# Key sums of linear attention as fp32 products with the features stationary

### What does this kernel compute?

```python
def phi(x):
    proj = np.einsum('bhsd,df->bhsf', x, w_phi)                    # 64 -> 128 features
    proj = proj - np.max(np.abs(proj), axis=-1, keepdims=True)
    return np.concatenate([np.exp(proj), np.exp(-proj)], axis=-1)  # 256 features
q_p, k_p = phi(q), phi(k)
kv = np.einsum('bhsf,bhsd->bhfd', k_p, v)       # key sums, 256 x 64 a head
z = np.sum(k_p, axis=2)                         # the 65th column of the key sums
num = np.einsum('bhsf,bhfd->bhsd', q_p, kv)
den = np.einsum('bhsf,bhf->bhs', q_p, z)[..., None] + 1e-06
x = num / den                                   # regrouped to 4608 x 512
# twice: logits = x @ w_gate (+ a bias in the first layer), the best of 8 experts per token,
# x = gate * (relu(x @ w1[e]) @ w2[e])           512 -> 1024 -> 512; the second also by a sigmoid gate
```

### What does the change do?

- Key sums: the exponentials of the keys, in fp32 and unsplit, are stationary (128 positions x 64 features), and the values with their column of ones move (65 columns). 40 products a pair, all in one place, give the sums with features on partitions. The shared tile is multiplied once per head, with the other head's values as zeros.
- The splits on GpSimd and VectorE, the second set of exponentials on ScalarE, the shared tile's step and the spread go.
- Gate columns: ScalarE evicts the sums twice, once for the numerators and once two heads side by side; two transposes, an eviction, two products with the gate weights (zeros for the other head) and an eviction of 16 columns a half follow.
- Loads of the values wait for the key sums, not for the split. An unused block keeps later tiles in their place. Loads of some registers in the layers are given bounds.

```diff
-            kp = sb("kp", [P, 9, 2 * FEAT], c=a)
-            kh = sb("kh", [P, 9, 2 * FEAT], f32r, c=a)
-            kl = sb("kl", [P, 9, 2 * FEAT], f32r, c=a)
-            vh = sb("vh", [P, 9, VP], f32r, c=a)
-            vl = sb("vl", [P, 9, DH], f32r, c=a)
-            kvt = sb("kvt", [VW, 4 * FEAT], c=a)
+            kp = sb("kp", [P, 2, CT, 2 * FEAT], c=a)
+            sb("apart", [P, ROOM], c=a)
+            kvc = sb("kvc", [P, 2 * P], c=a)
+            kvt = sb("kvt", [P, 2 * FEAT], c=a)
             kvs = sb("kvs", [P, 2, 2, NW], c=a)
-            msel = sb("msel", [VW, H, XW], c=a)
+            wgd = sb("wgd", [P, PPB, 2, E], c=a)
...
-            vs = [sb(f"vs{n}", [P, 9, VW], c=a) for n in range(3)]
+            vs = [sb(f"vs{n}", [P, 10, VW], c=a) for n in range(3)]
...
-                    eng.wait_ge(s_vs, i - 2)
+                    eng.wait_ge(s_kv, i - 2)
...
-                    tail = vs[r][:, 8, 0:DH] if dst is vs else tl[r][:, 0 if dst is ks else 1, :]
+                        tail = vs[r][:, 8 + t, 0:DH] if dst is vs else tl[r][:, 0 if dst is ks else 1, :]
...
-            def split_v(i):
-
-                r = i % 3
-                eng.wait_ge(s_load[r], loaded(i))
-                if i:
-                    eng.wait_ge(s_kv, 2 * i)
-                eng.tensor_copy(vh[:, :, 0:VW], vs[r][:, :, :]).then_inc(s_vh, 1)
-                eng.wait_ge(s_vh, i + 1)
-                eng.tensor_tensor(vl[:, :, :], vs[r][:, :, 0:DH], vh[:, :, 0:DH].bitcast(f32), ALU.subtract
-                                  ).then_inc(s_vs, 1)
...
-            def low_shared(i):
-
-                eng.wait_ge(s_kexp, 2 * i + 2)
-                eng.tensor_tensor(kl[:, MAIN, :], kp[:, MAIN, :], kh[:, MAIN, :].bitcast(f32), ALU.subtract
-                                  ).then_inc(s_kls, 1)
...
-            def evict_kvt(i, h):
-                eng.wait_ge(s_kv, 2 * i + h + 1)
-                eng.activation(kvt[:, 2 * h * FEAT:2 * (h + 1) * FEAT], (p_k, p_t)[h][0:VW, 0:2 * FEAT], ACT.Copy
-                               ).then_inc(s_kvt, 1)
+            def evict_kvc(i):
+                eng.wait_ge(s_kv, i + 1)
+                eng.activation(kvc[:, :].rearrange("p (g h d) -> p g h d", g=2, h=2),
+                               p_k[:, 0:4 * VW].rearrange("p (h g w) -> p g h w", h=2, g=2)[:, :, :, 0:DH], ACT.Copy
+                               ).then_inc(s_kvc, 1)
 
             def evict_kvs(i):
+                if i:
+                    eng.wait_ge(s_num, i)
+                eng.activation(kvs[:, :, :, 0:VW].rearrange("p h g w -> p (h g) w"),
+                               p_k[:, 0:4 * VW].rearrange("p (n w) -> p n w", w=VW), ACT.Copy)
+
+            def evict_kvt(i):
+                eng.wait_ge(s_tkv, i + 1)
+                eng.activation(kvt[:, :], p_t[:, 0:2 * FEAT], ACT.Copy).then_inc(s_kvt, 1)
+
+            def evict_gates(i):
                 eng.wait_ge(s_m, i + 1)
-                eng.activation(kvs[:, :, :, 0:XW].rearrange("p h g w -> p (h g) w"),
-                               p_k[:, 0:4 * XW].rearrange("p (n w) -> p n w", w=XW), ACT.Copy
-                               ).then_inc(s_kvs, 1)
+                eng.activation(kvs[:, :, :, VW:XW].rearrange("p h g e -> p g h e"),
+                               p_k[:, 4 * VW:4 * XW].rearrange("p (g h e) -> p g h e", g=2, h=2), ACT.Copy
+                               ).then_inc(s_kvg, 1)
...
-            def exp_k(i, h, dst, sign):
+            def exp_k(i, h, sign):
 
                 part, ready = ((slice(0, MAIN), s_dk), (slice(MAIN, 9), s_dt))[h]
-                done = s_kh if dst is kh else s_kexp
-                if dst is kh and sign == 1:
+                if sign == 1:
                     eng.wait_ge(ready, i + 1)
                     if i:
-                        eng.wait_ge(s_kl, 2 * i)
-                        eng.wait_ge(s_kls, i)
+                        eng.wait_ge(s_kv, i)
                 half = slice(0, FEAT) if sign == 1 else slice(FEAT, 2 * FEAT)
-                last = eng.activation(dst[:, part, half], dk[:, part, :], ACT.Exp, scale=float(sign))
+                last = eng.activation(kp[:, :, :, :].rearrange("p h c f -> p (h c) f")[:, part, half], dk[:, part, :],
+                                      ACT.Exp, scale=float(sign))
                 if sign == -1:
-                    last.then_inc(done, 1)
+                    last.then_inc(s_kexp, 1)
...
-                        evict_kvt(i - 1, h)
+                    evict_kvc(i - 1)
+                    evict_kvs(i - 1)
+                    evict_kvt(i - 1)
                 if i < PAIRS:
-                    exp_k(i, 0, kh, 1)
+                    exp_k(i, 0, 1)
                 if i:
-                    evict_kvs(i - 1)
+                    evict_gates(i - 1)
                 if i + 1 < PAIRS:
                     evict_xk(i + 1)
                 if i < PAIRS:
-                    exp_k(i, 0, kh, -1)
-                    exp_k(i, 0, kp, 1)
-                    exp_k(i, 0, kp, -1)
+                    exp_k(i, 0, -1)
                 if i % PPB == 2 and i > PPB:
                     route_exp(i // PPB - 1)
                 if i < PAIRS:
-                    for dst in (kh, kp):
-                        for sign in (1, -1):
-                            exp_k(i, 1, dst, sign)
+                    for sign in (1, -1):
+                        exp_k(i, 1, sign)
...
-            def low_k(i, h):
-                part = slice(5 * h, 5 * h + MAIN)
-                eng.wait_ge(s_kexp, 2 * i + h + 1)
-                eng.tensor_tensor(kl[:, part, :], kp[:, part, :], kh[:, part, :].bitcast(f32), ALU.subtract
-                                  ).then_inc(s_kl, 1)
...
+                    for r in range(3):
+                        for t in range(2):
+                            eng.memset(vs[r][t * TAIL:(t + 1) * TAIL, 8 + t, DH:VW], 1.0)
+                            last = eng.memset(vs[r][(1 - t) * TAIL:(2 - t) * TAIL, 8 + t, :], 0.0)
+                    last.then_inc(s_vset, 1)
...
-                    low_k(i, 0)
...
-                    low_k(i, 1)
...
-            def gather_kv(i, h):
-
-                dst = (p_k, p_t)[h][0:VW, 0:2 * FEAT]
-                first = 2 * i + h + 1
-                if h == 0:
-                    eng.wait_ge(s_vs, i + 1)
-                    if i:
-                        eng.wait_ge(s_kvs, i)
-                    else:
-                        eng.wait_ge(s_set, 1)
-                elif i + 1 < PAIRS:
-                    eng.wait_ge(s_xq, i + 2)
-                eng.wait_ge(s_kh, first)
-
-                def tiles(m, v_, k_):
-                    for c in range(MAIN):
-                        eng.matmul(dst[0:v_.shape[2], :], v_[:, 4 * h + c, :], k_[:, 5 * h + c, :],
-                                   start=m == 0 and c == 0, stop=False)
-
-                tiles(0, vh[:, :, 0:VW], kh)
-                tiles(1, vl, kh)
-                eng.wait_ge(s_kl, first)
-                tiles(2, vh[:, :, 0:VW], kl)
-
-            def shared_tile(i):
-
-                dst = [bank[0:VW, 0:2 * FEAT] for bank in (p_k, p_t)]
-                for m, (v_, k_) in enumerate(((vh[:, :, 0:VW], kh), (vl, kh), (vh[:, :, 0:VW], kl))):
-                    if m == 2:
-                        eng.wait_ge(s_kls, i + 1)
-                    for g in range(2):
-                        lanes = slice(TAIL * g, TAIL * g + TAIL)
-                        last = eng.matmul(dst[g][0:v_.shape[2], :], v_[lanes, 8, :], k_[lanes, MAIN, :],
-                                          start=False, stop=m == 2)
-                        if m == 2:
-                            last.then_inc(s_kv, 1)
-
-            def spread_kv(i):
-                if i == 0:
-                    eng.wait_ge(s_wg, 16)
-                    eng.wait_ge(s_msel, H)
-                eng.wait_ge(s_kvt, 2 * i + 2)
+            def gather_kv(i):
+
+                r = i % 3
+                eng.wait_ge(s_load[r], loaded(i))
+                if i:
+                    eng.wait_ge(s_kvg, i)
+                else:
+                    eng.wait_ge(s_set, 1)
+                    eng.wait_ge(s_vset, 1)
                 for h in range(2):
+                    eng.wait_ge(s_kexp, 2 * i + 2)
                     for g in range(2):
                         n = 2 * h + g
-                        for a in range(2):
-                            last = eng.matmul(p_k[HALF * a:HALF * (a + 1), n * XW:(n + 1) * XW],
-                                              kvt[:, n * FEAT + HALF * a:n * FEAT + HALF * (a + 1)],
-                                              msel[:, (2 * i + h) % H, :], start=True, stop=True)
+                        for c in range(CT):
+                            k_, v_ = (kp[:, h, c], vs[r][:, 4 * h + c, :]) if c < MAIN else (
+                                kp[:, 0, MAIN], vs[r][:, 8 + h, :])
+                            for a in range(2):
+                                at = g * FEAT + HALF * a
```

(95 more changed lines are left out.)

### What does the profiler show before the change?

One profiled execution on the slowest core, in us unless ns is written; L12 is line 12 of the kernel. 1 busy time (PEld: TensorE's weight loads), 2 busy tenths in 40 slices (PEclk: granted clock), 3 DMA queues, 4 the chain that ended last, 5 costly groups with the idle time before them and its releaser, 6 DMA issues. The chain is left out here.

```text
span 1451.3 us, 35060 instructions
## 1 busy us (share of the span) xinstructions
PE 1413.2 (97%) x10894; PEld 1221.0 (84%) x10894; DVE 773.6 (53%) x1412; ACT 588.8 (41%) x1026; POOL 525.0 (36%) x573
## 2 busy tenths in 40 slices
PE   7999999999899999999999999789999999999997
PEld 6999999999788888888888888678888888888886
DVE  4888888898965233244533234656223454344352
ACT  5788887888423221232421222413112233223231
POOL 3445554555641332332432333443223233232222
PEclk9999999999999999999999999889999999999999
DMA  5544444458344111223322112443211442242211
GB/s 131 120 110 107 100 111 111 106 120 227 106 168 152 45 37 38 45 89 88 111 87 38 45 38 65 126 146 115 90 45 35 161 160 95 100 156 102 95 37 42
DMA packets 180854, 141.65 MB, mean 98 GB/s; under 512 B 131131, under 2 KB 149947, under 8 KB 180160
## 3 DMA queue, kind: packets, MB, share of 16 engines
q1 hardware_dynamic: 156976, 92.43, 22.0%
q0 software_dynamic: 19936, 46.42, 10.8%
q10 hardware_dynamic: 3760, 0.33, 0.2%
HBM read 105.92 MB, written 32.67 MB: 95 GB/s over the span
## 5 line engine op out<-in xcount | busy, mean ns | idle before, releaser
L1748 PE MATMUL bank<-wts,hh 128*128 (+1 forms) x1280 | 327.3, 398 | 1.1 <-ACT hh L872 0.9
L1748 PEld LDWEIGHTS bank<-wts,hh 128*128 128x128 f32 x1280 | 235.7, 189 | 47.7 <-issue 1.6
L872 ACT ACTIVATE hh<-bank 128x512 fp32r<-128x512 f32 x160 | 87.0, 595 | 445.4 <-PE bank L1778 445.4
L1731 PE MATMUL bank<-wts,xh 128*128 (+1 forms) x640 | 257.6, 402 | 9.7 <-issue 5.4
L1733 PE MATMUL bank<-wts,xl 128*128 (+1 forms) x640 | 251.3, 393 | 0.0
L1732 PE MATMUL bank<-wts,xh 128*128 (+1 forms) x640 | 250.6, 392 | 0.0
L1364 DVE TENSOR_SCALAR ys<-bank,pair 128x512 f32<-128x512 f32 x80 | 60.0, 750 | 284.6 <-PE bank L1748 284.6
L1748 PE MATMUL bank<-wts,hl 128*128 (+1 forms) x640 | 172.6, 392 | 0.0
L655 POOL DMA_INDIRECT x_tokens<-ys,pair x43 | 43.8, 1019 | 326.1 <-DVE ys L1364 312.2
L1354 DVE TENSOR_SCALAR hid<-bank 128x512 f32<-128x512 f32 x80 | 55.1, 689 | 193.9 <-PE bank L1733 193.3
L655 POOL DMA_INDIRECT out<-ys,pair x40 | 40.7, 1016 | 312.0 <-DVE ys L1364 292.0
(11 more groups left out here) (289 smaller groups left out, 2366.5 us busy)
## 6 DMA issues: line engine op xcount, KB each, us to landing
raw<-in_moe_w SPq DMA_DIRECT2D x52, 1024.0 KB, 6.4
ks<-in_k SPq DMA_DIRECT2D x64, 128.0 KB, 3.0
qs<-in_q SPq DMA_DIRECT2D x64, 128.0 KB, 3.6
vs<-in_v SPq DMA_DIRECT2D x64, 128.0 KB
x_tokens<-xo SPq DMA_DIRECT2D x32, 256.0 KB, 4.2
wts<-raw POOLq DMA_DIRECT2D x4, 1024.0 KB, 7.9
xin<-x_tokens,pair POOLq DMA_INDIRECT x86, 4.4
bins<-pair,idx POOLq DMA_INDIRECT x83, 3.9
```

Source lines behind the costliest of these rows:

```text
L872: eng.activation(hh[:, half * 4:half * 4 + 4, :].rearrange("p a n -> p (a n)"), src[:, :], ACT.Copy).then_inc(s_hh, 1)
L1731: eng.matmul(dst[:, :], xh[:, c, :], wh, start=c == 0, stop=False)
L1748: last = eng.matmul(b_y[:, :], h_[:, c, :], wts[:, bass.ds(p_, 1), s_, at:at + D], start=c + m + s_ == 0, stop=c + m == FC)
```

### How long did it take before?

| what | value |
| --- | --- |
| time, median of 3 runs | 1453.25 us (1451.5 to 1455.68) |
| span of the profiled execution | 1451.3 us |
| mean granted TensorE clock | 0.992 |
| TensorE matmul busy | 1413.2 us, 97% |
| VectorE busy | 773.6 us, 53% |
| ScalarE busy | 588.8 us, 41% |
| GpSimd busy | 525.0 us, 36% |

### What happened to the run time?

Change in run time: +0.35%.

The changed kernel took 1457.56 us (1455.86 to 1463.62, six runs) against 1453.33 us for the kernel before in the same runs: a ratio of 1.0035, with a 95% interval of 1.002 to 1.0049. It is a little slower, by 4 to 5 us. The profiled execution, whose span is shown here, is the quickest of the six.

What follows compares the result with a forecast made beforehand. The prediction took each pair of heads to be bound by a loop of TensorE and VectorE, 11.22 us; 6.4 us from shorter key sums and 1 us from late pairs, off 1453.25, gave 1446 us, between 1433 and 1457.

Steps and rivals of the forecast that it cites:

- The loop of TensorE and VectorE: In each pair of heads, key projection to transposes, VectorE decides 6.11 of 11.22 us; savings beside it are worth nearly nothing.
- The size of the key sums: Key sums at each pair's end: 80 records at 32.5 ns, 2.80 us in place of 3.00, saving 0.2 us a pair.
- The rival that was named: Key sums: weight loads of 128x64 set the pace, 0.24 us more a pair, about 1461 us; slower given 0.16.
- the further 1 us: Over the pairs: an estimated saving of 1 us for pairs whose rankings make TensorE late.
- What counts is the key sums themselves: In each pair, only the key sums' own change counts: 0.2 us a pair, 6.4 us over 32 pairs.

### Why was the prediction wrong?

**The main cause.** The forecast was 1446 us, faster; the kernel took 1457.56 us, 0.35% more than before. The new key sums do save what was forecast and more, about 10 us over the pairs, and the saving is given back by loads that come too late. Two things make them late by the traces. The loads of a pair now wait for the key sums of the pair three earlier, because these read the value buffer directly, where before a copy on GpSimd freed it early: the last load's lead over its use fell from 13.7 to 4.7 us in the median. And the one queue that issues the loads and stores of the pairs needs 11.1 us for each pair where a fourth value buffer keeps it from waiting, while an undisturbed pair now lasts 10.9.

With a fourth value buffer, the value loads moved to GpSimd's queue, and the transposes of the keys no longer waiting for the values, the same kernel took 1443.61 us (ratio to before 0.9927, interval 0.9914 to 0.9941), 14 us less than as it was changed, and no wait for a load was left. With the buffer alone it took 1454.6 and 1450.7 us in two measurements. In the other direction, the kernel before with only its loads made to wait for the key sums, beside the bounds on register loads, lost 10 us. So late loads are shown to be the cause. How much of it is the later release, how much the queue's pace, and how much that the transposes of the keys wait for the values too, is not: the last two were changed together, and neither was tried without the fourth buffer.

**The loop of TensorE and VectorE: right.** The prediction said that VectorE's chain from the key projection to the transposes of the shifted queries sets a pair, so that what is saved beside it is worth nothing. This stretch was 7.37 us before and 7.37 us after, although the spread, a shared tile, VectorE's and GpSimd's splits and half of ScalarE's exponentials for the keys were gone. Outside this loop something was saved: at the turn to the layers TensorE waited 0.58 us for VectorE in place of 2.74, probably because VectorE has less to do there, which no run tested.

**The size of the key sums: right in direction, a little too small.** The estimate was 32.5 ns a record for 65 columns and 0.2 us a pair. The records come (2.56 - 0.22)/79 = 30 ns apart, 0.22 us being the length of one; sums and transposes together fell from 3.85 to 3.51 us, 0.34 us a pair, about 10 us over the pairs. The rival that was named, weight loads that hold a record at 38 ns, did not come true. Nor did the further 1 us that the forecast took for pairs late by rankings: the time above the shortest pair was 1.9 us before and 2.5 us with no load late.

**The step that failed.** "What counts is the key sums themselves": the prediction took a pair to be its loop of engines and counted nothing else. The changed wait of the loads was told among the changes and got no price, and neither did the queue that issues them. It could have been seen: before, the last load of a pair led its use by about 14 us, and the issues took 9.8 us of every 11.2. Moving the release of the value buffer from an early copy to the end of the key sums takes 7 us or more of that lead (first load 3.8 us after the start of the pair three earlier, then 11.0 and later), and the 4.7 us that are left are hardly more than one long issue (up to 3.6 us in this trace). A load that misses can cost more than its wait: in a wait of 3.7 us TensorE's granted clock fell to its lower level, 1.2 GHz, for 6.8 us, and that pair lost 6.2 us.

**A second term left out.** The bounds on register loads were listed among the changes and got no price either. The kernel before with these bounds alone took 2.9 us more (ratio 1.002, interval 1.0011 to 1.0028). In the profiles of the changed kernel, the layers are where it falls behind: it is 2.2 us ahead at their first product and loses 3.4 us between tiles 36 and 45, where the bounds alone lose 1.2; what the rest is stays open.

**What stays open.** With the fourth buffer alone, one profile shows a wait of 2.6 us for an eviction that ScalarE began late, and one of 2.5 us on TensorE with no releaser. They do not stand in the profile of the kernel with the value loads moved, but why they arose is not shown. Nor is it shown why single issues on the queue take up to 4 us.

The Trainium skill bears on the changed wait: "DMA: Bandwidth & Descriptors" says under "Anatomy of one DMA — SWDGE (gpsimd) path" that a semaphore wait is taken on the issuing sequencer, before dispatch, and not by the DMA engines. The trace agrees, here on SyncE's queue: the keys' and queries' buffers were free, yet their loads, first in the order of issue, moved from 3.8 us after the start of the pair three earlier to 11.0 and later with the wait for the values' buffer, which stands in front of all twelve.

### What carries over to other kernels?

When a buffer's last reader moves from an early copy to a late product, price the loads behind it: take the lead of the last issue over its use, subtract the time by which the release comes later, and compare with the longest issue in the trace (here 13.7 us, less 7.2, against issues of up to 3.6 us). Then hold the queue's issue time a pair against the new, shorter period, since an engine loop that gets faster than its load queue gains only while the lead lasts. Read every small side edit, such as a bound on a register load, as a term of the sum.

### What did the runs show of the hardware?

Halves of the array work side by side in fp32: two records of 128x64 stationary and 65 columns take 59 ns together, starting 6 to 7 ns apart, and one of 128x128 takes 112 ns, so that writing the sums as twice 64 features, 2.5 us, beats 128 features, 4.5 us. The Trainium skill states it of tiles in general, in "TensorEngine Tiling (Array Packing)", "Key Properties": different tiles can run weight loads and matmuls in parallel; the trace agrees.

One issue of a load on the queue took 0.6 us in the median and at times 2 to 4 us, with 14 of them 9.8 to 10.4 us a pair. And 251 more checks of register bounds on four sequencers cost the kernel before 2.9 us of 1453.
